# The last layer's output products as two halves of 256 columns

## The edit

The output products of the last layer run over the left 256 columns of the bank with all their terms, and then over the right 256 columns with all their terms. The waits and the three passes of a term are said again for the second half; the signal to VectorE stays behind the last pass, and the eviction is that of before, 512 columns in one instruction. The products of the mixture (`steps[-1] < MOE`) keep their 512 columns.

```diff
@@ -1440,9 +1440,12 @@
                     pe.wait_ge(s_ready, 2 * (steps[-1] - MOE) + (2 if j == 0 else 1))
                 if n >= 3:
                     pe.wait_ge(y_free, n - 2)
-                for k, (g, hi, lo) in enumerate(terms):
-                    pe.wait_ge(w2_ready, g + 1)
-                    ins = three(y_bank[n % 3], hi, lo, w2_of(g)[0], w2_of(g)[1], k == 0, k == len(terms) - 1)
+                parts = [slice(0, DM)] if steps[-1] < MOE else [slice(0, DM // 2), slice(DM // 2, DM)]
+                for part in parts:
+                    for k, (g, hi, lo) in enumerate(terms):
+                        pe.wait_ge(w2_ready, g + 1)
+                        ins = three(y_bank[n % 3][:, part], hi, lo, w2_of(g)[0][:, part], w2_of(g)[1][:, part],
+                                    k == 0, k == len(terms) - 1)
                 ins.then_inc(y_done, 1)
```

## The program it belongs to

```python
def _attn_ref(q, k, v):                 # 4 x 8 heads, 576 x 64
    scores = np.where(masks, scale * q @ k.T, -1e9)
    return softmax(scores) @ v          # (2304, 512) once heads are joined

def _moe_ref(x, w_gate, w1, w2):        # 2304 tokens, 8 experts, F = 1024
    P = balanced(np.exp(x @ w_gate))    # 8 rounds of row and column sums
    for e in range(E):
        out += P[:, e:e + 1] * (np.maximum(x @ w1[e], 0.0) @ w2[e])
    return out

def _moe2_ref(x, w_gate, w_val, w_out, rms_g):   # d_ff = 1536
    rms = np.sqrt(np.mean(x * x, axis=-1, keepdims=True) + 1e-06)
    xn = x / rms * rms_g
    g = xn @ w_gate
    silu = g * (1.0 / (1.0 + np.exp(-g)))
    val = xn @ w_val
    return (silu * val @ w_out).astype(np.float32)
```

## Baseline

| | before |
|---|---|
| median of 3 runs | 2076.51 us |
| profiled execution, span | 2075.1 us |
| TensorE matmul busy | 2056.7 us (99%), x10873 |
| TensorE weight load busy (overlaps matmul) | 1848.4 us (89%) |
| VectorE busy | 1339.2 us (65%) |
| ScalarE busy | 754.2 us (36%) |
| chain that ended last, by engine | PE 95%, DVE 3%, ACT 1%, issue 1% |
| granted TensorE clock | 9 of 9 tenths in all 40 slices |

### Profiler output for the unedited kernel

How to read it: one execution, slowest core, us unless ns; L and a number is a source line. 1 busy time by engine, 2 the same in 40 slices (tenths; PEclk the granted TensorE clock), 3 DMA queues, 4 the chain that set the end, 5 groups by cost and what they waited for, 6 DMA issues and landing times.

```text
span 2075.1 us, 29005 instructions
## 1 busy us (share of the span) xinstructions
PE 2056.7 (99%) x10873; PEld 1848.4 (89%) x10873; DVE 1339.2 (65%) x2478; ACT 754.2 (36%) x1714; POOL 246.6 (12%) x319
## 2 busy tenths in 40 slices
PE   9999999999999999999999999999999999999999
PEld 7889888998988998898898899899888899999998
DVE  6755766666656666666665666665666777676666
ACT  5642235333333333333333333323343444443332
POOL 1740011011000001101000001100112010010000
PEclk9999999999999999999999999999999999999999
DMA  6400111111111111111111111101110344555553
GB/s 209 140 1 21 44 44 44 44 49 46 52 58 58 44 44 44 44 48 44 54 51 64 44 44 44 44 21 36 57 46 26 115 169 175 191 198 196 197 200 112
DMA packets 107288, 164.00 MB, mean 79 GB/s; under 512 B 8624, under 2 KB 67728, under 8 KB 107152
## 3 DMA queue, kind: packets, MB, share of 16 engines
q1 hardware_dynamic: 107152, 162.15, 23.3%
HBM read 135.38 MB, written 26.74 MB: 78 GB/s over the span
## 4 chain that ended last, share of the span: by engine, by line
PE 95%; DVE 3%; ACT 1%; issue 1%; POOL 0%; DMA 0%; SPq 0%; DVEq 0%; ACTq 0%
PE ps L1399 30%; PE ps L1400 30%; PE ps L1398 30%; PE ps L1353 2%; PE ps L1324 1%; PE ps L1340 1%; DVE acc L1085 1%; PE ps L1315 0%; DVE acc L1081 0%; PE ps L1460 0%; PE ps L1363 0%; DVE wa_lo L1023 0%; PE ps L1482 0%; DVE h_lo L1101 0%; DVE x_lo L1012 0%
## 5 line engine op out<-in xcount | busy, mean ns | idle before, releaser
L1398 PE MATMUL ps<-x_hi,wa_hi 128*128 128x384 f32 x1596 | 538.6, 337 | 8.6 <-ACT h_sum L777 5.9
L1399 PE MATMUL ps<-x_lo,wa_hi 128*128 128x384 f32 x1596 | 537.2, 337 | 0.0
L1400 PE MATMUL ps<-x_hi,wa_lo 128*128 128x384 f32 x1596 | 535.8, 336 | 0.0
L1085 DVE SCALAR_TENSOR_TENSOR acc<-ps,plan,acc 128x512 f32<-128x512 f32 x504 | 375.8, 747 | 152.0 <-PE ps L1400 149.9
L1400 PE MATMUL ps<-w_hi,h_lo 128*128 128x512 f32 x1152 | 456.2, 396 | 0.0
L1399 PE MATMUL ps<-w_lo,h_hi 128*128 128x512 f32 x1152 | 454.4, 394 | 0.0
L1398 PE MATMUL ps<-w_hi,h_hi 128*128 128x512 f32 x1152 | 448.7, 390 | 2.3 <-DVE w_lo L1035 1.4
L1398 PEld LDWEIGHTS ps<-x_hi,wa_hi 128*128 128x128 f32 x1596 | 300.3, 188 | 33.2 <-ACT h_sum L777 8.4
L813 ACT ACTIVATE h_hi<-h_sum 128x384 fp32r<-128x384 f32 x288 | 151.3, 525 | 476.4 <-DVE h_sum L1095 476.4
L1399 PEld LDWEIGHTS ps<-x_lo,wa_hi 128*128 128x128 f32 x1596 | 300.3, 188 | 22.2
L1400 PEld LDWEIGHTS ps<-x_hi,wa_lo 128*128 128x128 f32 x1596 | 300.1, 188 | 0.0
(11 more groups left out here) (137 smaller groups left out, 2210.4 us busy)
## 6 DMA issues: line engine op xcount, KB each, us to landing
raw<-stream SPq DMA_DIRECT2D x180, 256.0 KB, 2.9
wb_hi<-kept_hi SPq DMA_DIRECT2D x18, 896.0 KB, 4.4
wb_lo<-kept_lo SPq DMA_DIRECT2D x18, 896.0 KB, 6.4
wa_hi<-kept_hi SPq DMA_DIRECT2D x17, 896.0 KB, 4.6
wa_lo<-kept_lo SPq DMA_DIRECT2D x17, 896.0 KB, 6.8
half_raw<-stream SPq DMA_DIRECT2D x48, 128.0 KB, 2.6
kept_hi<-half_hi SPq DMA_DIRECT2D x24, 256.0 KB, 2.4
kept_lo<-half_lo SPq DMA_DIRECT2D x24, 256.0 KB, 2.8
```

The costliest lines, as they stand in the source:

```text
L1085: ins = nc.vector.scalar_tensor_tensor(acc[:, tok, :], y, plan[:, tok, e:e + 1], acc[:, tok, :], ALU.mult, ALU.add)
L1398: nc.tensor.matmul(out_ap, a_hi, b_hi, start=first, stop=False, **free)
L1399: nc.tensor.matmul(out_ap, a_hi, b_lo, start=False, stop=False, **free)
L1400: return nc.tensor.matmul(out_ap, a_lo, b_hi, start=False, stop=last, **free)
```

## On the chip

About level: a run takes 0.24% more time than it did.

| | before | after |
|---|---|---|
| median | 2075.99 us (20 runs) | 2081.01 us (20 runs) |
| ratio, 95% interval | | 1.0024, 1.0016 to 1.0033 |
| profiled execution, span | 2075.1 us | 2077.8 us |
| TensorE matmuls | x10873 | x11520 |

The account below looks back on a forecast made before the run. TensorE's stream of passes was taken to bound the last layer: 1296 x 0.116 - 648 x 0.232 = 0, plus 2 to 3 ns of handover, waits and issue, +3 us, gives 2080 us, 8 times in 10 between 2075 and 2096 us.

Parts of the forecast that it names:

- What bounds the stretch: Last layer: TensorE's stream of passes sets the time; each nanosecond of step above 0.116 us costs 1.3 us.
- No column is saved or added: Last layer's streaming: 1296 passes of 0.116 us replace 648 of 0.232 us, a sum of 0.
- The load under half the columns: Last layer's output products: a load of about 0.111 us still just hides under a 0.116 us pass, 5 ns to spare.
- the allowance of 2 to 3 ns: Each halved pass in the last layer: handover, extra waits and issue add 2 to 3 ns, +3 us in all.
- Waits and issue: Last layer's halved passes: extra waits and issue, with handover, make up some 2 to 3 ns of each step.
- The other side: Last layer: imperfect overlap or doubled issue sets a 0.127 us step, +14 us, 2091 us; slower by over 0.2%: 0.44.
- The chances: Whole kernel's time: faster by over 0.2% 0.03, within 0.2% 0.53, slower by over 0.2% 0.44.
- A fixed cost per pass: Last layer's passes of 512 and 384 columns: both 0.45 ns a column, so no fixed cost at these widths.

## Looking back

### Why the prediction was right and where it was off

**What bounds the stretch.** The forecast was that TensorE's stream of passes sets the time of the last layer, so that every nanosecond of a pass's step is on the path. It was so: the layer's passes grew by 4.1 us in the trace, and the kernel's median by 5.0 us, with an interval of 3.3 to 6.9 us.

**No column is saved or added.** The sum of the streaming was put at zero, 1296 passes of 0.116 us for 648 of 0.232 us. With loads of 96 columns in place of 128 (a quarter of these products' tokens left out), and all 1296 passes, a product took 1.391 us, against 1.389 us before, and against 1.384 us with loads of 96 under uncut passes of 512 columns. Doubling the number of passes is in itself free, to within about 1 ns for each added pass.

**The load under half the columns: the step that failed.** The forecast took a bare load of 128 columns as 0.111 us and said that it still just hides under a pass of 0.116 us, with 5 ns to spare; it looked for 2 to 3 ns a pass from handover, waits and issue, +3 us and 2080 us. The printed product is slightly off (256 x 0.45 is 0.115, and 0.1155 us with the 0.451 ns a column of the trace), which leaves 4 to 5 ns. The size of the bare load was right: with the 512 columns cut into 192 and 320, passes of 192 columns could not hide it and came 0.112 us apart. That it hides was wrong. The step became 0.119 us on average, (1.427 - 1.389) / 12 = 3.2 ns a pass over its columns' time, and 1296 x 3.2 ns = 4.1 us, the layer's growth. This is the main cause of the measured slowdown: halving the moving columns left each load almost as long as the pass above it, and a load so long is not hidden in full. With loads cut to 112 columns, one token in eight left out, the loss halved (layer 403.0 us, where the kernel before had 401.0 and the changed one 405.1), with 96 it was gone (401.0 us). That the allowance of 2 to 3 ns came near the measured 3.2 ns is in part luck: no row stood behind it, and two of its three named parts had no share.

**Waits and issue.** They were named as possible shares of the 2 to 3 ns. With the waits that the second half repeats dropped the product stayed at 1.427 us to the nanosecond, and with loads of 96 columns the sequencer sent as many instructions in 1.391 us. Neither has a share that shows. Nor has the adding to the same columns in a row: with each pass run on the left and then on the right half the product was again 1.427 us.

**The other side.** The strongest case for a clear loss was that load and pass do not overlap perfectly when they are equally long, or that issuing sets the step: 0.127 us and 2091 us. The first half of it is the mechanism that came in, at 3.2 ns in place of its 11 ns. Its condition was too narrow: with loads of 112 columns, an estimated 0.112 x 112 / 128 = 0.098 us and so some 17 ns shorter than the pass, a product still took 1.411 us.

**The chances.** A ratio of 1.0024 is over 0.2%, so "slower by over 0.2%", with a chance of 0.44, came in rather than "within 0.2%", with 0.53. The interval of 1.0016 to 1.0033 holds the bound, so the runs show a slowdown but do not settle on which side of 0.2% it lies. With the excess taken at 3.2 ns in place of 2 to 3 the sum is +4.1 us, on the bound itself.

**A fixed cost per pass.** The obvious other reading, that each of the 648 added passes brings a fixed few nanoseconds, is excluded as the cause by the run with loads of 96 columns: same passes, 1.391 us a product. The Trainium skill, "TensorE: Matmul & The Clock Gate", section "Back-to-back issue gap", gives the isolated gap from one matmul to the next, at the full clock, as the columns over 2.4 plus 2.5 ns; 648 x 2.5 ns would be an estimate of +1.6 us. In this case's traces passes of 384 columns start 0.173 us apart and passes of 512 columns 0.231 us, both 0.451 ns a column with no fixed part left, and the measurement decides.

**What stays open.** Why a load of 0.11 us under 0.1155 us of streaming makes a step of 0.119 us, and why the loss fades with the load's length instead of ending at once, the runs do not say. They exclude waits, order of accumulation, number of instructions and a fixed cost per pass as its cause. The average also hides a course: in the changed kernel the medians over its 102 products are 0.117 us for each of the first two steps and 0.120 us for each of the last five, while with loads of 112 columns all but the last lie at 0.117 or 0.118 us. The Trainium skill, "TensorE: Matmul & The Clock Gate", section "Step-by-step: what each phase is for", says that loading the next weights does not steal SBUF read bandwidth from the running matmul. No run here shows which resource the two share or hand over; they show only that the overlap is not complete at this length.

### What to carry to other kernels

Before narrowing the moving side of a matmul, compare the pass's streaming time with the bare time of a weight load, read from a stretch where nothing hides it (here 0.11 us for 128 columns of four bytes, against 0.451 ns a moving column). Being just longer than the load is not enough: at 256 moving columns (0.1155 us) the price was 3 ns a pass with a load of 128 columns, 2 ns with 112 and none with 96, and at 192 columns the passes ran at the load's pace. Where a stretch is bound by TensorE, keep the widest moving tile unless the halves buy something elsewhere; here the eviction stayed the same, so there was nothing to gain.

### What the runs showed of the hardware

- The step is not simply the longer of load and pass: a load of 0.11 us (as read where nothing hides it) and a pass of 0.1155 us gave 0.119 us. By columns of the load, 96, 112 and 128, twelve passes took 1.391, 1.411 and 1.427 us.
- Passes of 320 columns behind passes of 192 took 0.150 us each on average where their columns need 0.144 us; the first of them took 0.17 us (1702.71 to 1702.88 in the trace of the kernel that cuts 512 columns into 192 and 320).
- Two passes in a row with the same stationary tile had it loaded twice and took as long as two with different ones, 1.427 us a product.
- A repeated semaphore wait that is already met added neither an instruction nor time: 216 of the changed kernel's 432 waiting loads lost their wait in the kernel that states it once, with 11521 records of loads in both and 1.427 us a product in both.
